# Attention front of a two-scale attention and two-layer expert kernel: result banks, value sums, splits and issue orders of pairs 0 to 3

## What was changed

In pairs 0 to 3 the value products go to other banks: the local results to banks 3 and 2 of the pair's four, the group result to the upper half of bank 2; the transposes move too. The next scores in these banks wait for copies of the transposes, not for the additions, and the group scores wait for the additions. For pairs 0 and 1 (`UNSUMMED`) the four value rows of a group are no longer summed on GpSimd; TensorE accumulates sixteen matmuls on the raw rows instead of four on the sums. GpSimd makes the low parts of chunks 6 and 7 of `w_in`, counted by a semaphore of their own. `results` is cut in `group_results` and `local_results`, and in the front the local results wait for the copy of the group result. The lists of GpSimd, ScalarE, VectorE and TensorE for the front are in another order, with fewer `keep_busy` matmuls. The load of pair 3's value rows comes after the last load of `w_in`.

```diff
@@ -50,6 +50,7 @@
 GSCALE = D ** -0.5 / FACTOR ** 2
 FRONT = 4
 FREE = PAIRS - FRONT
+UNSUMMED = 2
 
 BANDED = 2 * FRONT
 
@@ -82,7 +83,7 @@
 
 def t_order(i):
 
-    return (1, 3, 0, 2) if i > 1 else (0, 2, 1, 3)
+    return (1, 3, 0, 2) if i > 2 else (0, 2, 1, 3)
 
 
 
@@ -260,14 +261,18 @@
             return ps[:, pair_banks(i):pair_banks(i) + 2, 0:SLOTS * KEYS]
 
         def o_ps_pair(i, bank, at, count):
-            return ps[:, pair_banks(i) + (bank if i < FRONT else (2, 3, 0)[bank]), at:at + count]
+            if i < FRONT:
+                at += 2 * P if bank == 2 else 0
+                return ps[:, pair_banks(i) + (3, 2, 2)[bank], at:at + count]
+            return ps[:, pair_banks(i) + (2, 3, 0)[bank], at:at + count]
 
         def g_ps(i):
             return ps[0:2 * GQ, pair_banks(i) + 2, 0:G // GQ * G].rearrange("p (c g) -> p c g", g=G)
 
 
         def t_ps(i, x):
-            return ps[:, pair_banks(i) + (3, 2, 1, 0)[x], (0, 0, 2 * P, 0)[x]:512]
+            bank = (0, 2, 1, 3)[x] if i < FRONT else (3, 2, 1, 0)[x]
+            return ps[:, pair_banks(i) + bank, (0, 0, 2 * P, 0)[x]:512]
 
 
 
@@ -311,6 +316,7 @@
         out1_loaded = [sem(f"out1_loaded{n}") for n in range(2)]
         raw1_split = [sem(f"raw1_hi{n}") for n in range(2)]
         w1_ready = [sem(f"w1_ready{n}") for n in range(2)]
+        in_lo_last = sem("in_lo_last")
         qk_loaded = [sem(f"qk_loaded{n}") for n in range(2)]
         v4_loaded = [sem(f"v4_loaded{n}") for n in range(2)]
         vblk_loaded = [sem(f"vblk_loaded{n}") for n in range(2)]
@@ -404,7 +410,10 @@
 
             def load_v4(i):
                 n = i % 2
-                need(sp, v_paired, i - 1)
+                if i - 2 < UNSUMMED:
+                    need(sp, gout_ready, i - 1)
+                else:
+                    sp.wait_ge(v_paired, i - 1 - UNSUMMED)
                 sp.dma_start(v4[n][0:GC, :, :], v_rows[i]).then_inc(v4_loaded[n], DMA)
 
             def load_vblk(i):
@@ -439,8 +448,8 @@
             load_in1(2)
             load_vblk(2)
             load_qk(4)
+            load_in1(3)
             load_v4(3)
-            load_in1(3)
             load_vblk(3)
             sp.dma_start(gs[:], g_ln).then_inc(g_loaded, DMA)
             load_v4(4)
@@ -535,10 +544,10 @@
             def sum_v(i):
                 n = i % 2
                 pool.wait_ge(v4_loaded[n], DMA * (i // 2 + 1))
-                need(pool, v_summed, i)
+                need(pool, v_summed, i - UNSUMMED)
                 nc.gpsimd.tensor_tensor(vpairs[0:GC, :, :], v4[n][0:GC, :, 0:2 * D], v4[n][0:GC, :, 2 * D:4 * D],
                                         ALU.add).then_inc(v_paired, 1)
-                pool.wait_ge(v_paired, i + 1)
+                pool.wait_ge(v_paired, i + 1 - UNSUMMED)
                 need(pool, gout_ready, i - 1)
                 nc.gpsimd.tensor_tensor(vsums[n][0:GC, :, :], vpairs[0:GC, :, 0:D], vpairs[0:GC, :, D:2 * D],
                                         ALU.add).then_inc(v_summed, 1)
@@ -562,6 +571,11 @@
                 need(pool, h_ready, t - 1)
                 nc.gpsimd.tensor_tensor(x_lo[0][:, c, :], xT[:, c, t * P:(t + 1) * P], x_hi[0][:, c, :].bitcast(F32),
                                         ALU.subtract).then_inc(x_lo_ready, 1)
+
+            def split_in1(c):
+                pool.wait_ge(raw1_split[0], c + 1)
+                nc.gpsimd.tensor_tensor(in_lo[:, c, :], raw1[0][:, c, :], in_hi[:, c, :].bitcast(F32),
+                                        ALU.subtract).then_inc(in_lo_last, 1)
 
             def deviation(t):
                 a, c = stats[t % 2], small[t % 2]
@@ -645,26 +659,25 @@
             sum_q(0)
             sum_q(1)
             pool.wait_ge(q_summed, 4)
-            sum_v(0)
             group_probs(0)
             sum_q(2)
             sum_k(2)
             group_probs(1)
-            sum_v(1)
+            sum_v(2)
             sum_q(3)
-            pool.wait_ge(q_summed, 8)
+            sum_k(3)
             group_probs(2)
-            sum_k(3)
-            sum_v(2)
+            sum_v(3)
             split_quarter(0, 0)
+            group_probs(3)
             sum_q(4)
             sum_k(4)
-            group_probs(3)
-            sum_v(3)
             split_quarter(0, 1)
             split_quarter(0, 2)
+            split_quarter(0, 3)
+            for c in range(FC1 - 2, FC1):
+                split_in1(c)
             sum_v(4)
-            split_quarter(0, 3)
 
             for t in range(TILES):
                 i = pair_of(t)
@@ -803,7 +816,11 @@
                 act.wait_ge(lnT_ready, 2 * t + half + 1)
                 if t < 6:
 
-                    act.wait_ge(w1_ready[g], FC1)
+                    if g == 0:
+                        act.wait_ge(w1_ready[0], FC1 - 2)
+                        act.wait_ge(in_lo_last, 2)
+                    else:
+                        act.wait_ge(w1_ready[1], FC1)
                 else:
                     act.wait_ge(x2_ready, KC * (g - 1))
                 nc.scalar.activation(ln_hi[g % 2][:, 4 * half:4 * half + 4, r * P:(r + 1) * P],
@@ -857,36 +874,37 @@
             copy_probsT(0, 1)
             copy_probsT(0, 3)
             group_exp(1)
+            split_in1(0)
             copy_group_out(0)
-            split_in1(0)
-            split_in1(1)
             copy_probsT(1, 0)
             copy_probsT(1, 2)
-            group_exp(2)
+            local_exp(2)
             copy_probsT(1, 1)
             copy_probsT(1, 3)
-            local_exp(2)
+            split_in1(1)
+            group_exp(2)
             copy_group_out(1)
+            for x in t_order(2):
+                copy_probsT(2, x)
             split_quarter(0, 0)
             split_in1(2)
-            for x in t_order(2):
-                copy_probsT(2, x)
             group_exp(3)
             copy_group_out(2)
+            local_exp(3)
             split_quarter(0, 1)
             split_in1(3)
-            local_exp(3)
-            for c in range(4, 7):
-                split_in1(c)
+            split_in1(4)
             copy_probsT(3, 1)
             copy_probsT(3, 3)
-            split_quarter(0, 2)
+            split_in1(5)
+            copy_group_out(3)
             copy_probsT(3, 0)
             copy_probsT(3, 2)
-            copy_group_out(3)
-            local_exp(4)
+            split_quarter(0, 2)
+            split_in1(6)
             split_in1(7)
             split_quarter(0, 3)
+            local_exp(4)
             group_exp(4)
 
             for t in range(TILES):
@@ -1241,25 +1259,24 @@
             group_max(1)
             local_probs(1)
             group_sums(1)
+            local_shift(2)
             add_scales(0)
+            split_in1(0)
             group_max(2)
-            split_in1(0)
-            local_shift(2)
+            local_probs(2)
+            group_sums(2)
+            add_scales(1)
             split_in1(1)
-            probs(2)
-            add_scales(1)
             group_max(3)
-            split_in1(2)
             local_shift(3)
+            group_sums(3)
+            local_probs(3)
             add_scales(2)
-            probs(3)
             local_shift(4)
-            split_in1(3)
-            split_in1(4)
             add_scales(3)
+            for c in range(2, FC1 - 2):
+                split_in1(c)
             group_max(4)
-            for c in range(5, FC1):
-                split_in1(c)
 
             for t in range(TILES):
                 i = pair_of(t)
@@ -1402,8 +1419,8 @@
 
                 if i > FRONT:
                     pe.wait_ge(gout_copied, i)
-                else:
-                    need(pe, out_added, 3 * (was + 1))
+                elif was >= 0:
+                    pe.wait_ge(prT_copied, 4 * was + (2 if was < 3 else 4))
                 for h in range(2 if i < BANDED else 0):
                     nc.tensor.matmul(s_ps(i)[:, h, :], ident_bf[:], band_bf[:].rearrange("p s k -> p (s k)"),
                                      start=True, stop=False)
@@ -1425,7 +1442,7 @@
                 if i > FRONT:
                     pe.wait_ge(out_added, 3 * i)
                 else:
-                    need(pe, gout_copied, was + 1)
+                    need(pe, out_added, 3 * (was + 1))
                 for c in range(G // GQ):
                     last = nc.tensor.matmul(g_ps(i)[:, c, :], qgT[n][:, c, :], kgT[n][:], start=True, stop=True)
                 last.then_inc(gscores_ready, 1)
@@ -1434,7 +1451,8 @@
                 n = i % 2
                 if x == 0:
                     pe.wait_ge(probs_ready, i + 1)
-                    need(pe, prT_copied, 4 * (before_in_banks(i) + 1))
+                    if i >= FRONT:
+                        pe.wait_ge(prT_copied, 4 * (before_in_banks(i) + 1))
                     for m in range(4):
                         s = 2 * (m % 2)
                         last = nc.tensor.transpose(t_ps(i, x)[:, m * P:(m + 1) * P],
@@ -1457,17 +1475,32 @@
```

(77 more changed lines are left out.)

## The computation

```python
# attention: q, k, v are (4, 8, 576, 64); scale = 1/8; 16 pairs of heads
q_d, k_d, v_d = mean over 4 neighbouring positions            # (4, 8, 144, 64)
out_d = softmax(scale * q_d @ k_d.T) @ v_d                    # "group" part
scores = where(|i - j| < 4, scale * q @ k.T, -1e9)            # "local" part, a band
x = repeat(out_d, 4) + softmax(scores) @ v                    # -> (2304, 512)
# layer 1: d_ff 1024
h = x @ w_in;  solu = h * softmax(h)
x = layer_norm(solu) * g_ln @ w_out
# layer 2: d_ff 2048
h = x @ w_in2; result = (h * cos(h)) @ w_out2
```

## The kernel as it stood

| what | value |
|---|---|
| time, median of 3 runs | 683.17 us (682.79 to 683.84) |
| span of the profiled execution | 683.4 us |
| PE busy | 673.7 us (99%) |
| DVE busy | 438.3 us (64%) |
| ACT busy | 405.2 us (59%) |
| POOL busy | 204.9 us (30%) |
| PE in the first four 17 us slices | 7, 8, 9, 9 tenths |
| chain that ended last | PE 96%, DVE 3%, issue 1%, ACT 1% |

### One profiled run, no edit

One profiled execution on the slowest core, in us unless ns is written; L12 is line 12 of the kernel. 1 busy time (PEld: TensorE's weight loads), 2 busy tenths in 40 slices (PEclk: granted clock), 3 DMA queues, 4 the chain that ended last, 5 costly groups with the idle time before them and its releaser, 6 DMA issues.

```text
span 683.4 us, 12796 instructions
## 1 busy us (share of the span) xinstructions
PE 673.7 (99%) x4767; PEld 598.9 (88%) x4767; DVE 438.3 (64%) x836; ACT 405.2 (59%) x857; POOL 204.9 (30%) x301
## 2 busy tenths in 40 slices
PE   7899999999999999999999999999999999999998
PEld 4678889889889899999899988999889998899986
DVE  6788887665662233358787879966665676555563
ACT  4668976555564756466566666654544766444544
POOL 5898854554523555402122231400000000000000
PEclk9999999999999999999999999999999999999999
DMA  8973422222000000536434445443222336322202
GB/s 278 276 226 129 140 91 78 77 76 77 26 1 1 1 1 1 185 139 226 176 138 166 179 155 211 129 179 109 108 108 107 119 128 242 142 110 107 108 2 92
DMA packets 20286, 82.78 MB, mean 121 GB/s; under 512 B 1920, under 2 KB 8064, under 8 KB 17152
## 3 DMA queue, kind: packets, MB, share of 16 engines
q1 hardware_dynamic: 20224, 81.96, 34.6%
HBM read 62.56 MB, written 19.40 MB: 120 GB/s over the span
## 4 chain that ended last, share of the span: by engine, by line
PE 96%; DVE 3%; issue 1%; ACT 1%; POOL 0%; ACTq 0%; POOLq 0%; DVEq 0%
PE ps L1683 29%; PE ps L1660 26%; PE ps L1546 15%; PE ps L1508 15%; PE ps L1528 2%; PE ps L1480 2%; PE ps L1430 1%; PE ps L1415 1%; PE ps L1466 1%; PE ps L1440 1%; PE ps L1455 1%; PE ps L1555 1%; DVE soft L1124 0%; PE ps L1444 0%; DVE xT L1175 0%
## 5 line engine op out<-in xcount | busy, mean ns | idle before, releaser
L1660 PE MATMUL ps<-y_parts,w_parts 128*128 128x384 f32 x1008 | 184.7, 336 | 0.0
L1660 PEld LDWEIGHTS ps<-y_parts,w_parts 128*128 128x128 f32 x1008 | 177.2, 188 | 3.8 <-ACT part L973 0.2
L1683 PE MATMUL ps<-wo,g_hi 128*128 128x512 f32 x576 | 178.2, 390 | 0.0
L1683 PEld LDWEIGHTS ps<-wo,g_hi 128*128 128x128 f32 x576 | 107.5, 188 | 20.6
L1683 PE MATMUL ps<-wo,g_lo 128*128 128x512 f32 x288 | 113.0, 392 | 0.0
L1318 DVE TENSOR_TENSOR h<-ps,part 128x384 f32<-128x384 f32 x72 | 40.0, 555 | 99.7 <-PE ps L1660 99.5
L1546 PE MATMUL ps<-ln_hi,w_split 128*128 128x384 f32 x384 | 103.3, 339 | 0.0
L973 ACT ACTIVATE part<-ps 128x384 f32<-128x384 f32 x72 | 35.2, 489 | 70.8 <-PE ps L1660 70.8
L1508 PE MATMUL ps<-w_split,x_hi 128*128 128x512 f32 x288 | 72.8, 395 | 0.7 <-DVE xT L1179 0.5
L1546 PEld LDWEIGHTS ps<-ln_hi,w_split 128*128 128x128 f32 x384 | 69.8, 188 | 0.0
L1546 PE MATMUL ps<-ln_lo,w_split 128*128 128x384 f32 x192 | 64.3, 335 | 0.0
(11 more groups left out here) (116 smaller groups left out, 956.8 us busy)
## 6 DMA issues: line engine op xcount, KB each, us to landing
w_parts<-w_kept SPq DMA_DIRECT2D x16, 1792.0 KB, 7.3
w_kept<-w_parts SPq DMA_DIRECT2D x8, 1792.0 KB, 6.7
qk_in<-in_qk SPq DMA_DIRECT2D x16, 586.0 KB, 3.9
vblk<-in_v_blocks SPq DMA_DIRECT2D x16, 384.0 KB, 5.7
v<-in_v_rows SPq DMA_DIRECT2D x16, 288.0 KB
result<-o_sb SPq DMA_DIRECT2D x18, 256.0 KB, 6.0
xT<-in_w_in SPq DMA_DIRECT2D x8, 512.0 KB, 7.8
raw_wo<-in_w_out SPq DMA_DIRECT2D x8, 512.0 KB, 8.6
```

Of the source, the lines that this page charges most:

```text
L1660: last = nc.tensor.matmul(product_ps(s, k), w[:, m, a, c, :], y_parts[:, n, b, c, :], start=(not adds and c == 0 and m == 0 and n == 0), s ...
L1683: last = nc.tensor.matmul(o_ps(tile), g[n][:, t * P:(t + 1) * P], wo[:, p, w, f, :], start=(first and m == 0), stop=(done and m == 2))
```

## Timing with the edit

Run time went up by 1.0%.

The changed kernel takes 690.63 us (median of 4 runs, 690.21 to 690.94) against 683.5 us for the kernel before in the same session (682.79 to 683.85): ratio 1.0103, 95% interval 1.009 to 1.0115. It is 7.1 us slower. The direction was forecast. The size was not: the forecast of 684.8 us is 1.3 us over 683.5 us, and its range ended at 687.2 us.

What follows compares the result with a forecast made beforehand. The prediction took TensorE to bound the kernel from about 40 us on, with VectorE setting the pace before. A 0.5 us gain ahead of the first tile and a 2.2 us loss after it summed to +1.7 us, 684.8 us; range 681.4 to 687.2 us.

Steps and rivals of the forecast that it cites:

- The late maximum: Between first and second tile: four splits precede pair 4's maximum, VectorE idles through exponentials; 5.8 us instead of 3.1, second tile 2.2 us later.
- 0.5 us off for slack: Between 39.20 and 49.87 us: some 0.5 us of the 2.7 us longer VectorE stretch is hidden by slack.
- the two terms: Ahead of pair 4's transposes: 2.7 us longer on VectorE, less some 0.5 us hidden by slack, giving 2.2 us.
- The clock: Slow-clock stretch at 20 to 30 us, granted 0.83; if it goes, worth 1.5 us more, counted only towards 681.4 us.
- the mean of 0.84 us for a weight split: Low-part splits on VectorE, priced at 0.84 us each: 2.5 us for three, 3.4 us for four.
- the two splits on GpSimd: Between first and second tile: moving two splits to GpSimd doesn't help there; no size given.
- The first tile: Ahead of 39.20 us: 2.5 us less VectorE work, 2 us given back for waits, 0.5 us gain kept.
- the 2 us for the waits: Ahead of 39.20 us: VectorE waits more for other engines, so 2 us of the saving is given back.
- its own saving of 2.5 us: Before the last add of pair 3: VectorE has two low-part splits instead of five, 2.5 us less work.
- each pair's sixteen matmuls: Pairs 0 and 1 on TensorE: sixteen value matmuls instead of four, up to 2.2 us more for each pair.
- its way to the other side: VectorE waits no more than today, 2.5 us stays, slow clock goes for 1.5 us: -4.0 + 2.2 gives 681.4 us.

## Looking back

### Why the prediction had the direction and not the size

**The main cause.** The kernel is 7.1 us slower chiefly because the end of the attention front, between the start of the first token tile and that of the second, became 5.34 us longer (16.00 instead of 10.66 us). About half of that (2.62 us) is pair 4's transposes starting later, because the maximum came late and because VectorE and GpSimd held each other up, and half (2.72 us) is the slower clock of TensorE behind the idle time that this left. With the old order of that tail alone put back (all eight weight splits on VectorE, three of them before the last additions, the maximum of pair 4's group scores first; GpSimd's value sums of pair 4 before its last activation split), the changed kernel took 685.24 us, so the tail is 5.4 us of the loss.

**The late maximum: right as a mechanism, and its size nearly right by luck.** The prediction said that four splits ahead of the maximum would leave VectorE idle during the group exponentials and delay pair 4's transposes. It lengthened VectorE's chain by 2.7 us, took 0.5 us off for slack and had the transposes, and with them the second tile, 2.2 us later against the first. VectorE did idle 1.46 us there and the transposes came 2.62 us later against the first tile (8.20 instead of 5.58 us). But the two terms were both too small: the group probabilities were ready 8.14 us after the start of the first tile instead of 3.53 us, 4.6 us later, and 2.05 us of that was hidden by slack. Their difference is close to the 2.2 us only because the two errors nearly cancel. Two things were left out.

*The clock: the step that failed most, a term put at nothing.* TensorE idled 2.14 us before the transposes, and its granted clock then was 0.50 (1.2 GHz) until about 54.3 us. The same work took 7.80 us instead of 5.08 us, 2.72 us more. With ten useless matmuls in the idle time the profiled execution stayed at 2.4 GHz and the kernel took 688.34 us, 2.3 us less. The prediction looked at the clock only as a gain to be had between 20 and 30 us and not as the price of the idle time that a later start of the transposes brings. The Trainium skill ("TensorE: Matmul & The Clock Gate", What's actually happening) says that the clock gate follows how busy the engine has been of late and has these two levels; this trace agrees, with 0.50 after the idle time and 1.00 with it filled.

*VectorE and GpSimd hold each other up.* The prediction took the mean of 0.84 us for a weight split as a constant and wrote that the two splits on GpSimd do not help. They hurt, there. A split on VectorE took 0.62 us when the row ran through and 1.24 us on average while GpSimd split too; GpSimd's last activation split, 0.46 us elsewhere, took 2.81 us beside four VectorE splits, and a value sum of 0.72 us took 3.42 us. So the work moved to GpSimd (1.27 us per split instead of 0.62 us) was hardly done beside VectorE's but in turn with it, and GpSimd ended its own only 0.5 us before VectorE's inverse sums were ready. An estimate from these durations: had neither slowed the other, the group probabilities would have been ready 5.7 us after the start of the first tile by VectorE's chain (8.14 us less 2.47 us, since its splits took 4.95 instead of 2.48 us) and about 6.3 us by GpSimd's list (0.46 + 2.54 + 1.28 + 0.72 + 0.90 us from 39.43 us on), and TensorE, through with the tile's work at about 6 us, would hardly have idled. With the maximum moved first alone the kernel took 691.47 us, with GpSimd's value sums moved first alone 691.94 us, with both 688.22 us: two chains, and shortening one brings nothing. The 0.84 us was a mean of both cases. The Trainium skill ("SBUF — State Buffer", SBUF: two separate sides) says that a VectorE operation with two SBUF inputs and a GpSimd operation that reads SBUF need the same pair of ports, that whoever starts first has it for the whole instruction, and that the other stands still. The traces agree that one stands still while the other works. They show more than that: in three of them the GpSimd operation lasted through a whole row of three or four splits and not through one, even where its record starts 0.34 us before the first of them; in the changed kernel's the two engines alternated.

The two GpSimd splits alone, put into the kernel before, cost nothing (683.72 us, interval 0.9993 to 1.0012): there only one VectorE split runs beside them and the value sums are done. It is the move together with the four splits and the value sums in the same 5 us that costs.

**The first tile: wrong by 1.9 us.** The prediction gave it a gain of 0.5 us, from three fewer splits on VectorE (2.5 us) less 2 us for longer waits. It starts 1.4 us later (39.06 instead of 37.66 us). The step that failed is the 2 us for the waits: taken by its own saving of 2.5 us, they gave back 3.9 us. The chief term is the value sums on TensorE, though each pair's sixteen matmuls were priced too high (up to 2.2 us more; they took 2.18 instead of 0.72 us, 1.46 us more). VectorE idled 1.56 us before the additions of pair 1, and 2.01 us before the last additions of pair 3. Put alone into the kernel before, with the change's order of loads, the value sums on TensorE cost 1.15 us (684.62 us), and taken out of the version with the old tail they gave back 1.1 us (684.10 us). The order of the last group scores and local results on TensorE, swapped alone in the changed kernel, gave nothing (690.68 us).

**A wait for data that the prediction did not have.** In the changed kernel GpSimd waits for the value rows of pair 3 before it can go on to that pair's group probabilities: 1.90 us in its trace, 4.09 us in that of the version with the old tail, where the first tile started at 40.48 us. Neither trace of the kernel before has this wait. It comes with the value sums on TensorE: the buffer is free only after pair 1's sixteen matmuls, so the load is issued at 24.11 us instead of 19.77 us. With the sums back on GpSimd it was issued at 19.18 us and GpSimd did not wait. So it belongs to the 1.1 us above; its own share isn't shown.

**A base that was not the usual one.** The prediction read its tile starts from an execution of the kernel before with half clock for a few microseconds (0.83 between 20 and 30 us, span 683.4 us) and, as its way to the other side, counted on winning 1.5 us there. The other profiled execution has no such stretch: at a clock of 1.00 its span is 681.9 us, and its first tile starts at 37.66 us. There was nothing to win.

**What stays open.** One of the four executions of the changed kernel took 690.21 us at a mean clock of 1.00, where the other three, at 0.995, took 690.42 to 690.94 us. No trace of it was kept. So the half-clock stretch is not in every execution, and something else made up for it in that one; a later first tile, as in the traces with late value rows, would do it, but this is not shown. The new banks with the earlier scores, with the tail and the sums put back, took 684.10 us, and with two mended orders on GpSimd, one on TensorE and the order of the loads 683.87 us (0.9997, interval 0.9986 to 1.0009). That they bring any gain isn't shown, only that the first tile can start 1.4 us sooner and that most of it is given back by the third. How the 3.0 us that remain between the version with both orders mended (688.22 us) and the old tail (685.24 us) divide was read from waits of its trace (0.46, 0.39 and, at pair 5, 1.22 us) and not tried.

### What to carry to other kernels

Before work is moved from VectorE to GpSimd, look at what each will run at that moment: operations on SBUF of both engines took turns here, and the mean of a group hides which of them waited. Where a change makes the bounding TensorE idle, add to the wait the slower clock that may follow: here 2.1 us of idle time cost another 2.7 us. And where a wait has two chains that end within half a microsecond, test them together, since either one alone showed nothing here. Read a start time from two profiled executions before a sum rests on it.

### What the runs showed of the hardware

- Weight splits of 128x512 on VectorE took 0.62 us alone (2.48 us for four) and 1.24 us on average, 0.68 to 1.78 us, beside GpSimd's (4.95 us for four); GpSimd's took 1.27 us alone and 1.73 us beside them.
- A GpSimd operation of 0.46 us lasted 2.81 us and one of 0.72 us lasted 3.42 us while VectorE ran four splits in a row.
- After 2.14 us without work TensorE ran at a granted clock of 0.50 for about seven microseconds, although it was busy nearly all the time from then on (0.94 us of the first full microsecond, later 1.00).
- One profiled execution of the kernel before had a half-clock stretch with no idle time of TensorE over 0.7 us in the ten microseconds ahead of it; the other profiled execution of the same program had none. It moved the first tile by 1.5 us.
- With the load of pair 3's value rows moved later, GpSimd's wait for them was 1.90 us in one execution and 4.41 us in that of a version alike up to there.
